# Attention of a fused attention and expert kernel: from one head per operation in units of 288 tokens to tiles of 64 queries, two on the partitions, one operation per pair of heads

### What is the reference?

```python
# q, k, v: (2, 8, 576, 64); window 32, dilation 4 for heads 4..7
scores = scale * q @ k.T
mask_plain = (rel >= 0) & (rel < 32)
mask_dil = (rel >= 0) & (rel < 128) & (rel % 4 == 0)
attn = softmax(where(mask, scores, -1e9))
x = (attn @ v) as (1152 tokens, 512)
# 4 experts of width 1024 over all tokens, weighted by normalised domain probabilities
x = sum_e p[:, e] * (relu(x @ w1[e]) @ w2[e])
# a rational layer of width 2048: g = P(h) / (Q(h) + 1e-6)
out = g(x @ w_in) @ w_out
```

### What was edited?

The queries come in tiles of 64 against 96 keys, and two tiles are stacked on the 128 partitions. There are four units of 256 tokens (two for each sequence of the batch) and one of 128 tokens, the last 64 of both sequences, whose dilated tiles have 32 rows; so there are 20 blocks in place of 16. Mask, maximum, inversion, normalisation, the copy of the transposed tiles and the semaphores are one for a pair of heads, not one for a head. A big block has four exponentials of 128 rows and four transposes; a small one has two of each. The tokens are reordered on the host to fit, and put back at the end. The order at the start changes: all of the first units' scores are made sooner, the fillers fall from 22 to 12, parts of the first expert's inner products stand between the later blocks, and VectorE takes two of the weight conversions. Blocks 12 to 19 stand one in each slot, from the last slot of the second unit on. The masks are made anew, the one of the small dilated blocks by sixteen selections.

```diff
-UNITS = 4
-GN = BATCH * SEQ // UNITS
+GN, TQ = 256, 64
+TK = TQ + BAND
 HALVES = SEQ // GN
-
-TILES = (3, DIL)
-TQ = (GN // 3, GN // DIL)
-TK = (TQ[0] + BAND, TQ[1] + BAND)
-QK_COLS = (GN + GN + BAND, GN + DIL * TK[1])
+UNITS = BATCH * HALVES
+REST = SEQ - HALVES * GN
+REST_TQ = BATCH * REST // DIL
 PAIRS = HEADS // 2
-
-SOFT = 6
+BIG_BLOCKS = UNITS * PAIRS
+BLOCKS = BIG_BLOCKS + PAIRS
+TILES = GN // TQ
+QK_MAX = GN + DIL * TK
+
+SOFT = 3
 LAG = 3
-FIRST_PAIRS = PAIRS
 
 FILLERS_FIRST = 4
-FILLERS = (4, 4, 7, 3)
-MASK_AT = (0, PLAIN, HEADS, HEADS + PLAIN)
+FILLERS = (3, 0, 5, 0)
+MASK_AT = (0, PAIRS // 2, BIG_BLOCKS)
...
+def tokens_of_block(w):
+    return GN if is_big(w) else BATCH * REST
+
+
+def tiles_of_block(w):
+    return tokens_of_block(w) // tile_rows(w)
+
+
+def key_step(w):
+
+    return TQ if is_big(w) and not is_dilated(w) else TK
+
+
+def qk_columns(w):
+    return tokens_of_block(w) + key_step(w) * (tiles_of_block(w) - 1) + TK
...
+def block_of_slot(k, f):
+
+    if k < 2 and f % 2 == 0:
+        return (k + 1) * PAIRS + f // 2
+    if (k, f) == (1, FC - 1):
+        return UNITS * PAIRS - PAIRS
+    if k == 2 and f < FC - 1:
+        return UNITS * PAIRS - PAIRS + 1 + f
+    return None
...
+        def score_banks(w):
+
+            first = H_BANKS if w < PAIRS and w % 2 else H_BANKS + 3
+            return banks[:, first:first + 2, 0:stacks(w) * TK]
+
+        def turned_bank(w):
+            return ps_h[:, w % 2, :] if w < PAIRS else ps_o[:, 2, :]
 
         def value_bank(w):
-            return ps_o[:, 2, :] if w % 2 else ps_b
+            return ps_o[:, 2, :] if w < PAIRS and w % 2 else ps_b
...
-                g, pair = divmod(w, PAIRS)
-                kind = kind_of(2 * pair)
-                pe.wait_ge(qk_in[pair], 16 * (g + 1))
-                step = TK[1] if kind else TQ[0]
-                for t in range(TILES[kind]):
+                pair, rows, first_key = w % PAIRS, tile_rows(w), tokens_of_block(w)
+                pe.wait_ge(qk_in[pair], 16 * (w // PAIRS + 1))
+
+                if w >= 2:
+                    pe.wait_ge(masked, w if w > PAIRS else w - 1)
+                per_stack = tiles_of_block(w) // stacks(w)
+                for t in range(tiles_of_block(w)):
+                    s, a = divmod(t, per_stack)
                     for half in (0, 1):
-                        buf = qk[kind][half * HD:(half + 1) * HD, pair % 2, :]
-                        last = nc.tensor.matmul(score_bank(2 * w + half)[0:TQ[kind], t * TK[kind]:(t + 1) * TK[kind]],
-                                                buf[:, t * TQ[kind]:(t + 1) * TQ[kind]],
-                                                buf[:, GN + t * step:GN + t * step + TK[kind]],
+                        buf = qk[half * HD:(half + 1) * HD, pair, :]
+                        key = first_key + t * key_step(w)
+                        last = nc.tensor.matmul(score_banks(w)[a * rows:(a + 1) * rows, half, s * TK:(s + 1) * TK],
+                                                buf[:, t * rows:(t + 1) * rows], buf[:, key:key + TK],
                                                 start=True, stop=True)
-                        if t == TILES[kind] - 1:
-                            last.then_inc(scored, 1)
+                last.then_inc(scored, 1)
 
             def turn(w):
-                kind = kind_of(2 * w % HEADS)
-                for u in (2 * w, 2 * w + 1):
-                    pe.wait_ge(normed, u + 1)
-                    for t in range(TILES[kind]):
-                        last = nc.tensor.transpose(turned_bank(u)[0:TK[kind], t * TQ[kind]:(t + 1) * TQ[kind]],
-                                                   soft[0:TQ[kind], u % SOFT, t * TK[kind]:(t + 1) * TK[kind]],
-                                                   ident[0:TQ[kind], 0:TQ[kind]])
-                    last.then_inc(turned, 1)
+                pe.wait_ge(normed, w + 1)
+                if w == PAIRS:
+                    pe.wait_ge(xa_lo, w)
+                for n in range(columns(w)):
+                    last = nc.tensor.transpose(turned_bank(w)[0:TK, n * P:(n + 1) * P], soft[:, w % SOFT, n, :],
+                                               ident[:, :])
+                last.then_inc(turned, 1)
 
             def fill(w, n):
 
                 if w >= 2:
-                    pe.wait_ge(xa_lo, w - 1)
+                    pe.wait_ge(xa_lo, w - 1 if w < PAIRS else w)
                 for _ in range(n):
                     nc.tensor.matmul(value_bank(w)[:, 0:P], ident[:, :], ident[:, :], start=True, stop=True)
 
             def values(w):
 
-                g, pair = divmod(w, PAIRS)
-                kind = kind_of(2 * pair)
-                pe.wait_ge(pt_ready, 2 * w + 2)
-                pe.wait_ge(v_in[pair], 16 * (g + 1))
+                pair, rows = w % PAIRS, tile_rows(w)
+                pe.wait_ge(pt_ready, w + 1)
+                pe.wait_ge(v_in[pair], 16 * (w // PAIRS + 1))
                 if w >= 2:
-                    pe.wait_ge(xa_lo, w - 1)
-                for t in range(TILES[kind]):
+                    pe.wait_ge(xa_lo, w - 1 if w < PAIRS else w)
+                for t in range(tiles_of_block(w)):
                     for half in (0, 1):
-                        last = nc.tensor.matmul(
-                            value_bank(w)[half * HD:(half + 1) * HD, t * TQ[kind]:(t + 1) * TQ[kind]],
-                            vv[kind][0:TK[kind], pair % 2, half, t, :],
-                            pt[0:TK[kind], half, t * TQ[kind]:(t + 1) * TQ[kind]], start=True, stop=True)
-                        if t == TILES[kind] - 1:
-                            last.then_inc(valued, 1)
...
-            pe.wait_ge(masked, 2)
             scores(2)
-            pe.wait_ge(masked, 4)
             scores(3)
+            scores(4)
             turn(0)
+            turn(1)
             fill(0, FILLERS[0])
             values(0)
-            turn(1)
-            pe.wait_ge(masked, 6)
-            scores(4)
-            fill(1, FILLERS[1])
             values(1)
             turn(2)
             fill(2, FILLERS[2])
             values(2)
             turn(3)
-            fill(3, FILLERS[3])
+            inner_product(0, 0, range(DC - 1))
             values(3)
-
+            inner_product(0, 1, range(DC - 1))
+            inner_product(0, 0, range(DC - 1, DC))
+            scores(5)
+            turn(4)
+            inner_product(0, 1, range(DC - 1, DC))
+            values(4)
+            scores(6)
+            inner_product(0, 2)
+            inner_product(0, 3, range(DC - 1))
+            turn(5)
+            inner_product(0, 3, range(DC - 1, DC))
+            values(5)
+            scores(7)
+            outer_of_slot(0, 3)
             for k in range(UNITS - 1):
-                for f in range(0, FC, 2):
-                    w = (k + 1) * PAIRS + f // 2
+                for f in range(FC):
+                    if k == 0 and f <= LAG:
+                        continue
+                    w = block_of_slot(k, f)
                     inner_product(k, f)
-                    if k == 0 and f == 0:
-                        pe.wait_ge(masked, HEADS + 2)
-                        scores(w + 1)
-                    if not (k or f >= LAG):
-                        inner_product(k, f + 1, range(DC - 1))
-
-                    pe.wait_ge(masked, min(2 * w + 4, UNITS * HEADS))
-                    turn(w)
-                    if k or f >= LAG:
-                        outer_of_slot(k, f)
-                    else:
-                        inner_product(k, f + 1, range(DC - 1, DC))
-                    values(w)
-                    if w + 2 < UNITS * PAIRS:
-                        scores(w + 2)
-                    if k or f >= LAG:
-                        inner_product(k, f + 1)
-                    outer_of_slot(k, f + 1)
+                    if w is not None:
+                        turn(w)
+                    outer_of_slot(k, f)
+                    if w is not None:
+                        values(w)
+                        if w + 2 < BLOCKS:
+                            scores(w + 2)
...
-            def exponentials(u):
-                head = u % HEADS
-                n = TQ[kind_of(head)]
-                act.wait_ge(maxed, u + 1)
-                rows = as_tiles(soft[:, u % SOFT], head, n)
-                for t in range(TILES[kind_of(head)]):
-                    last = nc.scalar.activation(rows[:, t, :], rows[:, t, :], ACT.Exp, scale=-1.0,
-                                                bias=neg_max[0:n, u % SOFT, t:t + 1],
-                                                accum_out=row_sum[0:n, u % SOFT, t, 0:1])
-                last.then_inc(exped, 1)
-
-            def take_turned(u):
-                act.wait_ge(turned, u + 1)
-                if u >= 2:
-                    act.wait_ge(valued, u - 1)
-                n = TK[kind_of(u % HEADS)]
```

(151 more changed lines are left out.)

381 lines of the change are left out of this document (183 added, 198 removed).

### What did one profiled run look like?

The page is one execution under the profiler, slowest core; times in us unless marked ns, Lnnn a source line. Parts: engine busy times, 40 slices in busy tenths (PEclk is TensorE's granted clock), DMA queues, the critical chain, the costliest instruction groups (busy, mean ns, idle before and its releaser), DMA issues.

```text
span 647.6 us, 10568 instructions
## 1 busy us (share of the span) xinstructions
PE 637.5 (98%) x3904; PEld 568.5 (88%) x3904; DVE 404.6 (62%) x799; ACT 332.8 (51%) x831; POOL 278.0 (43%) x277
## 2 busy tenths in 40 slices
PE   7999999999999999999999999999999999999998
PEld 6888888899888989898889889889899988899996
DVE  7655544775764556334456234438988888889896
ACT  6987564243431343211343211336887787877774
POOL 5794222127761587300686100335722577732221
PEclk9999999999999999999999999999999999999999
DMA  8824100002220122100032000111440000001011
GB/s 312 276 66 137 65 14 1 1 2 91 71 81 17 33 96 100 33 1 1 33 107 91 33 0 1 37 62 50 152 157 0 2 2 0 2 2 49 1 49 50
DMA packets 19612, 36.88 MB, mean 57 GB/s; under 512 B 3240, under 2 KB 4264, under 8 KB 19560
## 3 DMA queue, kind: packets, MB, share of 16 engines
q1 hardware_dynamic: 19560, 36.20, 16.4%
HBM read 33.84 MB, written 2.36 MB: 56 GB/s over the span
## 4 chain that ended last, share of the span: by engine, by line
PE 93%; ACT 4%; DVE 1%; issue 1%; DMA 0%; DVEq 0%; ACTq 0%
PE ps_o L683 38%; PE ps_h L599 23%; PE ps_h L657 14%; PE ps_q L657 6%; PE ps_a L683 5%; PE ps_b L683 3%; ACT scratch L802 2%; PE ps_a L535 1%; PE ps_o L569 1%; ACT scratch L812 1%; PE ps_b L569 0%; PE ps_a L547 0%; DMA scratch<-in_qk_dil 0%; PE ps_q L547 0%; PE ps_b L719 0%
## 5 line engine op out<-in xcount | busy, mean ns | idle before, releaser
L683 PE MATMUL ps_o<-w_hi,h_hi 128*128 128x512 f32 x360 | 142.9, 397 | 0.1
L683 PE MATMUL ps_o<-w_lo,h_hi 128*128 128x512 f32 x360 | 142.2, 395 | 0.0
L683 PE MATMUL ps_o<-w_hi,h_lo 128*128 128x512 f32 x357 | 141.6, 397 | 0.0
L1447 POOL TENSOR_TENSOR w_lo<-raw,w_hi 128x512 fp32r<-128x512 f32 x32 | 41.5, 1319 | 157.1 <-ACT w_hi L856 157.1
L599 PE MATMUL ps_h<-x_hi,w_hi 128*128 128x384 f32 (+1 forms) x320 | 104.5, 327 | 0.0
L599 PE MATMUL ps_h<-x_lo,w_hi 128*128 128x384 f32 (+1 forms) x320 | 102.4, 320 | 0.0
L599 PE MATMUL ps_h<-x_hi,w_lo 128*128 128x384 f32 (+1 forms) x320 | 102.2, 319 | 0.0
L1461 POOL TENSOR_TENSOR h_lo<-rational,h_hi 128x384 fp32r<-128x384 f32 x47 | 47.7, 1015 | 108.7 <-ACT h_hi L1037 108.7
L683 PEld LDWEIGHTS ps_o<-w_hi,h_lo 128*128 128x128 f32 x357 | 67.0, 188 | 16.0
L683 PEld LDWEIGHTS ps_o<-w_lo,h_hi 128*128 128x128 f32 x360 | 67.6, 188 | 11.3
L683 PEld LDWEIGHTS ps_o<-w_hi,h_hi 128*128 128x128 f32 x360 | 67.7, 188 | 11.2 <-issue 0.4
(11 more groups left out here) (156 smaller groups left out, 1434.7 us busy)
## 6 DMA issues: line engine op xcount, KB each, us to landing
raw<-in_weights SPq DMA_DIRECT2D x24, 512.0 KB, 3.6
raw<-in_weights SPq DMA_DIRECT2D x32, 256.0 KB, 2.6
raw_last<-in_weights SPq DMA_DIRECT2D x16, 256.0 KB, 6.1
scratch<-in_qk_dil SPq DMA_DIRECT2D x8, 352.0 KB, 5.1
scratch<-in_qk_plain SPq DMA_DIRECT2D x8, 304.0 KB, 4.3
out_t<-acc SPq DMA_DIRECT2D x9, 256.0 KB, 2.1
scratch<-in_v_dil SPq DMA_DIRECT2D x8, 208.0 KB
scratch<-in_v_plain SPq DMA_DIRECT2D x8, 192.0 KB, 4.0
```

The costliest lines, as they stand in the source:

```text
L683: last = nc.tensor.matmul(sum_bank(k, t), h[:, cols], w[:, f, :], start=f == 0 and i == 0, stop=f == FC - 1 and i == 2)
L1447: last = nc.gpsimd.tensor_tensor(w1_lo[:, 2 * p + c].rearrange("p a b -> p (a b)"), raw1[:, c], w1_hi[:, 2 * p + c].rearrange("p a b -> p ...
```

### How long did it take before?

| | |
|---|---|
| time, median of 3 runs | 649.67 us (649.63 to 649.7) |
| the profiled execution's own time | 649.41 us |
| its span | 647.6 us |
| TensorE busy | 637.5 us, 98% of the span |
| VectorE busy | 404.6 us, 62% |
| ScalarE busy | 332.8 us, 51% |
| GpSimd busy | 278.0 us, 43% |
| TensorE busy in 0 to 16 us, 16 to 32 us, 32 to 48 us | 11.84, 14.88, 15.29 us |
| ScalarE busy in the same | 10.82, 14.52, 13.58 us |
| GpSimd busy in the same | 8.39, 11.36, 15.05 us |
| exponentials with their row sums on ScalarE, 112 | 42.1 us, 384 ns each |

### What was expected?

TensorE, busy for 98% of the span, was taken to set the time: 649.7 - 6.5 (start) + 1 (woven blocks) = 644.2 us, put at 644.8 us for waits in the slots; range 641.5 to 649.0.

### Did it help?

Change in run time: -0.25%.

The changed kernel took 647.46 us (median of 20 runs, 646.56 to 650.47), the kernel before 649.66 us (median of 20, 649.43 to 650.11): a ratio of 0.9975, 95% interval 0.9966 to 0.9985. It is faster by 2.2 us in the medians, where 4.9 us were forecast. Its times are also spread over 3.9 us, where those of before lie within 0.7.

A forecast was written before the change was run, and what follows sets the result against it.

The forecast's parts named there:

- the start: Up to the first outer product: 16 exponentials in place of 28, first expert near 16 us not 23.09; some 6.5 us gained.
- The bound: Whole kernel: TensorE sets the time, busy for 98% of the span and hardly waiting from 23 us on.
- The woven blocks: Blocks between the first expert's products: twelve of 256 tokens save about 3.5 us, four small ones add 4.4; net 1 lost.
- The way to the other side: Stacked tiles not side by side, slow first products, late outer product: start gives 2, woven blocks cost 4; 652 us; slower 0.10.

The follow-up runs named there:

- the version without both waits: Changed kernel with queries and keys loaded ahead of values, transposes of blocks 0 and 1 ahead of block 4's scores, second unit's loads among the weights: 643.34 us.

### Why was the prediction wrong?

The direction was right and the size was not: 644.8 us was forecast, 641.5 to 649.0, a gain of 4.9 us; 647.46 us was measured, a gain of 2.2, with an interval of 0.15% to 0.34%. What is missing is in the start, where the sum had no term for waits for loads.

**The bound.** That TensorE sets the time and that behind the start only its own work counts is right. From the first inner product of 384 columns on, with which the part that the change doesn't touch begins, both kernels take 533.4 us.

**The woven blocks: right in the net, with some luck in the parts.** (A block is one pair of heads of one unit of queries; the woven ones stand between the first expert's products.) The forecast was that twelve blocks of 256 tokens save 3.5 us, 0.29 each, four small ones add 4.4, 1.1 each, and 1 us is lost. The stretch that holds ten big blocks and the four small ones grew by 0.84 us. But a big block costs TensorE 1.74 us against 2.21 before, 0.47 less, and the small ones cost 1.33 (dilated) and 1.12 (plain), 4.9 in all: saving and cost both were sized too small, and the two errors cancel. Stacked score tiles do run side by side: the sixteen records of a big block's scores (96 columns each) take 0.49 us from their start to the next product, where the sixteen of a dilated block before (104 columns) took 0.86 (24.75 to 25.61 us). The Trainium skill says in "TensorE: Matmul & The Clock Gate", "Part 3: Packing small matmuls — row/col tiling", that small products in different tiles of the array run concurrently, and this case's trace agrees.

**The start: the step that failed.** The prediction took ScalarE for the chain of the start: it worked "ScalarE's order through from 6.1 us on by the old durations", set the first inner product, with which the first expert begins, near 16 us and gave the start 6.5 us. In the profiled execution the first inner product came at 20.50 us, and the start gave 3.3 us (first outer product from 35.67 to 32.37). ScalarE's durations were right, 0.36 us for an exponential with its row sum, but ScalarE no longer was the chain: it was idle 2.1 us in the middle of it, until TensorE's transposes came. With the exponentials cut from 28 to 16, the start is bound by loads, and the sum had no term for them, though the profile before shows the DMA engines 89% busy in its first 32 us. Two waits for data stand one behind the other:

1. The change puts the scores of blocks 3 and 4 ahead of the first transpose in TensorE's order. Their inputs land at 9.44 and 11.40 us; the transpose, whose data is ready at 8.92, starts at 12.25. With the transposes of blocks 0 and 1 moved ahead of the scores of block 4, it starts at 10.01 us and the first inner product at 17.68 in place of 20.50.
2. The values of block 4, the first of the second unit, are loaded behind 4 MB of the first expert's weights. In the six kernels that leave the order so and ask sooner, the products with them start at 25.3 to 27.0 us, after waits of 1.3 to 5.1 us. The kernel before asked for them at 28.1 us, and the changed kernel in its profiled executions at 25.9 us, with no wait for them to be seen. The kernel with the transposes moved waits 2.8 us for them, has half the granted clock behind the wait, and takes 648.97 us, more than the changed kernel.

So with the first wait shortened alone the kernel runs into the second and gains nothing. With the second unit's loads moved among the weights alone it takes 645.35 us; with these loads and the transposes moved 643.92; and with queries and keys loaded ahead of values too 643.34, where the start gives 5.9 us of the forecast 6.5. That is the main cause: **waits for loads hold back what is missing of the forecast gain; with the two shortened or gone the kernel gains 5.8 to 6.3 us, not 2.2.** (That is more than the 4.9 forecast, so these edits also bring something that the forecast didn't count on.) Moving the second unit's loads in the kernel before changes nothing (649.65 us against 649.60).

Part of the loss is clock. The mean granted clock of an execution of the changed kernel is full in only 11 of 32 (median 646.93 us) and lower in 21 (median 648.20); with the loads moved it is full in 17 of 18. But executions with a full clock also gained by the loads, from 646.93 to about 645.0 us, and the profiles, with first outer products at 32.37 and 31.84 us, show only 0.53 of that. Where the rest sits stays open.

**The way to the other side.** The prediction named 652 us for the case that stacked tiles don't run side by side (they do), that the first products are slow for want of fillers (identity products that keep TensorE busy in gaps), and that weights keep the outer product late. The slow products are there: the transposes of the first two blocks take 1.73 us to the next product, where with more fillers they take 0.92. With the late load out of the way, eight more identity products between the scores brought the first outer product 1.5 us sooner in the profiled execution, but the medians show no gain (645.58 and 645.35 us), so this price isn't settled. Also open is where the slower executions of the changed kernel, up to 650.47 us, lose their clock: both profiles of it are of faster ones. That the spread falls from 3.9 to 1.2 us in the version without both waits (though in four runs only) points to the loads.

### What carries over to other kernels?

When a change shortens an engine's chain at the start, sum the bytes in the queue ahead of each load that the chain needs, divide by the rate that the profile shows, and set each landing beside the new time at which it is asked for: the chain goes on at the later of the two. Here that gives 24.0 us for a load whose products started at 25.34, so leave a microsecond or two. TensorE took its work in the order of the program (a transpose with its data ready at 8.92 us started at 12.25, behind scores that waited for loads), so work that waits for a load belongs behind work whose data is ready, and a small load that is needed soon belongs ahead of large ones that are needed later. Look also at what a moved load waits for itself: here it held four chunks of weights until 16.8 us, without a cost that the times show. An edit that removes one of two waits in a row can show nothing, or a loss (648.97 us against 647.46 here); judge it together with the other.

### What did the runs show of the hardware?

An idle stretch on TensorE can cost more than its length. In the kernel with queries and keys first and the transposes moved, TensorE had no products from 22.1 to 25.5 us; the granted clock fell to 0.50 (1.2 GHz) at 24.4 us and stayed there until about 31 us, although products ran again from 25.5 us. With identity products in the gap it stayed at 1.00. Waits of 2.42, 2.83, 2.92 and 5.14 us at the same place in other kernels also brought it to 0.50, and with those of 2.42 and 2.92 us it fell only in a second wait, of 1.02 and 1.10 us, with 0.7 us of products between the two. Waits of 0.3 us, and in one profile two of 1.26 and 1.14 us one after the other, left it at 1.00.

Small products stop getting cheaper: sixteen value records of 32 moving columns take 0.59 us (96.47 to 97.06), sixteen of 64 columns 0.62 (78.74 to 79.36). This is part of why the small dilated blocks cost more than assumed.

When a load is issued and when its data can be used can come apart: with the load issued at 13.4 us or at 20.7 us behind the same weights, the products with these values started at 25.34 and 25.50 us. And the issue of a table of 2 KB held the issuing queue for 8.82 us behind eight loads of weights, and for 1.6 to 4.1 us where it came after 20 us; moving it behind the load changed no time (649.48 us against 649.46).
